# One reciprocal for both softmaxes, and the third batch's tokens issued ahead of the dense weights

**Trace summary.** How to read it: one execution, slowest core, us unless ns; L and a number is a source line. 1 busy time by engine, 2 the same in 40 slices (tenths; PEclk the granted TensorE clock), 3 DMA queues, 4 the chain that set the end, 5 groups by cost and what they waited for, 6 DMA issues and landing times.

```text
span 1774.5 us, 24194 instructions
## 1 busy us (share of the span) xinstructions
PE 1756.0 (99%) x8617; PEld 1437.8 (81%) x8617; DVE 1133.1 (64%) x1595; ACT 552.5 (31%) x854; POOL 741.7 (42%) x430
## 2 busy tenths in 40 slices
PE   7999999999999999999999999999999999999999
PEld 3887878778888888888888888888888888888887
DVE  6555555557866666666656667766666666666665
ACT  6333334532222223232222224223323223223231
POOL 3100001834444444444444456545545545545541
PEclk9999999999999999999999999999999999999999
DMA  6101020011111111111111111211111111111111
GB/s 244 48 1 48 0 83 1 1 37 36 48 48 48 48 47 47 35 42 40 47 47 47 47 47 47 101 48 48 47 54 64 47 47 47 47 59 59 47 47 59
DMA packets 26688, 89.29 MB, mean 50 GB/s; under 512 B 3088, under 2 KB 3088, under 8 KB 25872
## 3 DMA queue, kind: packets, MB, share of 16 engines
q1 hardware_dynamic: 26640, 88.63, 14.2%
HBM read 84.16 MB, written 4.46 MB: 50 GB/s over the span
## 4 chain that ended last, share of the span: by engine, by line
PE 97%; DVE 1%; DMA 1%; ACT 1%; issue 0%; POOL 0%; SPq 0%; POOLq 0%
PE bank L1417 13%; PE bank L1419 13%; PE bank L1418 13%; PE bank L1401 11%; PE bank L1402 11%; PE bank L1403 11%; PE bank L1363 3%; PE bank L1365 3%; PE bank L1364 3%; PE bank L1347 2%; PE bank L1349 2%; PE bank L1348 2%; DMA xT<-xT 1%; PE bank L1436 1%; PE bank L1336 1%; PE bank L1435 1%
## 5 line engine op out<-in xcount | busy, mean ns | idle before, releaser
L1089 DVE SCALAR_TENSOR_TENSOR yacc<-bank,gate_now,yacc 128x512 f32<-128x512 f32 x500 | 375.0, 750 | 248.6 <-PE bank L1419 247.7
L508 POOL TENSOR_TENSOR experts_w_even<-experts_w_even_whole,experts_w_even 128x1024 fp32r<-128x1024 f32 x96 | 231.2, 2409 | 251.3 <-ACT experts_w_even L779 212.6
L508 POOL TENSOR_TENSOR experts_w_odd<-experts_w_odd_whole,experts_w_odd 128x1024 fp32r<-128x1024 f32 x96 | 231.9, 2416 | 218.3 <-ACT experts_w_odd L779 168.4
L793 ACT ACTIVATE experts_hidden<-experts_hidden_whole 128x512 fp32r<-128x512 f32 x192 | 121.4, 632 | 540.6 <-DVE experts_hidden_whole L1149 287.4
L508 POOL TENSOR_TENSOR experts_w_even_whole<-experts_w_even_whole 128x256 f32<-128x256 f32 (+1 forms) x96 | 102.5, 1068 | 340.7 <-DMA experts_w_even_whole<-e 328.2
L1115 DVE SCALAR_TENSOR_TENSOR experts_hidden<-experts_hidden_whole,experts_hidden 128x512 fp32r<-128x512 f32 x192 | 235.2, 1225 | 0.7 <-ACT experts_hidden L793 0.7
L1417 PE MATMUL bank<-experts_w_odd,experts_hidden 128*128 128x512 f32 x512 | 199.5, 390 | 0.1
L1417 PE MATMUL bank<-experts_w_even,experts_hidden 128*128 128x512 f32 x512 | 199.4, 390 | 0.0
L1419 PE MATMUL bank<-experts_w_odd,experts_hidden 128*128 128x512 f32 x512 | 199.2, 389 | 0.0
L1419 PE MATMUL bank<-experts_w_even,experts_hidden 128*128 128x512 f32 x512 | 199.2, 389 | 0.0
L1418 PE MATMUL bank<-experts_w_even,experts_hidden 128*128 128x512 f32 x512 | 199.2, 389 | 0.0
(11 more groups left out here) (166 smaller groups left out, 3025.1 us busy)
## 6 DMA issues: line engine op xcount, KB each, us to landing
experts_w_even_whole<-e SPq DMA_DIRECT2D x64, 512.0 KB, 3.2
experts_w_odd_whole<-e SPq DMA_DIRECT2D x64, 512.0 KB, 3.2
st<-w SPq DMA_DIRECT2D x32, 256.0 KB, 4.6
xT<-xT SPq DMA_DIRECT2D x8, 512.0 KB, 9.2
xn<-xn SPq DMA_DIRECT2D x4, 1024.0 KB, 8.0
out<-yacc SPq DMA_DIRECT2D x9, 256.0 KB, 2.0
out<-yacc SPq DMA_DIRECT2D x2, 1024.0 KB, 4.7
sT<-sT SPq DMA_DIRECT2D x1, 256.0 KB, 2.6
```

The lines of the kernel that those rows point to most:

```text
L508: return nc.gpsimd.tensor_tensor(out, a, b, ALU.subtract)
L793: nc.scalar.activation(hidden(g, i, j, 0), src, ACT.Relu).then_inc(s_hi, 1)
L1089: last = v.scalar_tensor_tensor(yacc[:, t], src[:], gcur[:, i:i + 1], yacc[:, t], ALU.mult, ALU.add)
```

**Timings so far.**

- median of 3 runs: 1775.28 us (1774.94 to 1775.36)
- profiled execution: 1776.34 us, span 1774.5 us
- busy: TensorE matmul: 1756.0 us, 99%
- busy: VectorE: 1133.1 us, 64%
- busy: ScalarE: 552.5 us, 31%
- busy: GpSimd: 741.7 us, 42%
- TensorE, slices of 1/40 of the span: 7 tenths in the first, 9 (90% or more) in all others
- DMA: 244 GB/s in the first slice, 50 GB/s over the span

**Reference program.**

```
scores  = scale * x @ state.T       ; a  = softmax(scores)  ; xread = a @ state     # first softmax
scores2 = scale * state @ x.T       ; a2 = softmax(scores2) ; sread = a2 @ x        # second softmax
# each softmax: subtract the maximum of the row, exp, divide by (sum + 1e-9)
# x: 4 batches, 8 heads, 512 tokens, 64; state: 32 rows per head
attn = concatenate([xread, sread])                       # 2304 tokens of 512
h = attn @ w_in ; x = (h - tanh(h)) @ w_out              # dense, 2048 hidden
# then 8 gated experts of 1024 hidden, gates by eight Sinkhorn steps
```

**Modification.**

- The sums of both softmaxes stand side by side in one buffer of 17 columns (16 of the first, 1 of the second), two buffers deep. One addition and one reciprocal work on all 17, after both exps; one semaphore tells GpSimd that they are ready.
- The third batch's xT is issued after the first two batches' tokens, ahead of the first dense weights (1 MB). Its xn and the fourth batch's tokens follow these, and the second dense weights (1 MB) come last.
- On ScalarE, the copy of the state reads stands ahead of m_hi instead of behind it, and the first piece of w2 is split after the last state tokens instead of after group 4.

```diff
 sync:
             sp.dma_start(sT[:], sT_d).then_inc(s_sT_in, 16)
-            load_xT_group(0, 0)
-            load_xT_group(0, 1)
-            sp.dma_start(xn[:, 0], xn_d[0]).then_inc(s_xn[0], 16)
-            load_x(1)
+            for b in range(2):
+                load_xT(b)
+                load_xn(b)
+            load_xT(2)
             for s in range(HF):
                 load_w1(0, s)
+            load_xn(2)
+            load_xT(3)
+            load_xn(3)
             for s in range(HF):
                 load_w2(0, s)
-            for b in range(2, B):
-                load_x(b)
 gpsimd:
-                pool.wait_ge(s_r2, i + 1)
-                nc.gpsimd.tensor_tensor(e2[:, i % 2], e2[:, i % 2], r2[:, i:i + 1].broadcast_to([P, S]),
+                pool.wait_ge(s_r, i + 1)
+                nc.gpsimd.tensor_tensor(e2[:, i % 2], e2[:, i % 2], r12[:, i % 2, 4 * ST:].broadcast_to([P, S]),
                                         ALU.mult).then_inc(s_a2, 1)
-                pool.wait_ge(s_r1, i + 1)
                 e1 = a1[:, i % 2].rearrange("p t (h n) -> p (t h) n", n=NS)
-                nc.gpsimd.tensor_tensor(e1, e1, r1[:, i % 2].unsqueeze(2).broadcast_to([P, 4 * ST, NS]),
+                nc.gpsimd.tensor_tensor(e1, e1, r12[:, i % 2, 0:4 * ST].unsqueeze(2).broadcast_to([P, 4 * ST, NS]),
                                         ALU.mult).then_inc(s_a1, 1)
 scalar:
                 if i + 2 < G:
                     exp2(i + 2)
+                sread_copy(i)
                 if i - 1 in PIECES_AT:
                     m_hi(0, *PIECES_AT[i - 1])
-                sread_copy(i)
                 if i + 1 < G:
                     probs2_T(i + 1)
 ...
                 if i + 2 < G:
                     exp1(i + 2)
-                if i == HF:
-                    w2_hi(0, 0)
             state_tokens(G - 1)
+            w2_hi(0, 0)
 vector:
-            def reciprocal2(i):
+            def reciprocals(i):
+
+                dve.wait_ge(s_e1, i + 1)
+                own(v.reduce_sum(r12[:, i % 2, 0:4 * ST], a1[:, i % 2].rearrange("p t (h n) -> p (t h) n", n=NS), X_AX))
                 dve.wait_ge(s_e2, i + 1)
-                own(v.tensor_scalar(r2[:, i:i + 1], r2[:, i:i + 1], EPS, None, ALU.add))
-                v.reciprocal(r2[:, i:i + 1], r2[:, i:i + 1]).then_inc(s_r2, 1)
-
-            def reciprocal1(i):
-                dve.wait_ge(s_e1, i + 1)
-                own(v.reduce_sum(r1[:, i % 2], a1[:, i % 2].rearrange("p t (h n) -> p (t h) n", n=NS), X_AX))
-                own(v.tensor_scalar(r1[:, i % 2], r1[:, i % 2], EPS, None, ALU.add))
-                v.reciprocal(r1[:, i % 2], r1[:, i % 2]).then_inc(s_r1, 1)
+                own(v.tensor_scalar(r12[:, i % 2], r12[:, i % 2], EPS, None, ALU.add))
+                v.reciprocal(r12[:, i % 2], r12[:, i % 2]).then_inc(s_r, 1)
 ...
                 if i + 2 < G:
                     shift1(i + 2)
-                    reciprocal2(i + 2)
                 if i + 3 < G:
                     maxima2(i + 3)
                 if i + 2 < G:
-                    reciprocal1(i + 2)
+                    reciprocals(i + 2)
```

More of the change, by code:

```diff
@@ L154, in build @@
         nb2 = sb("nb2", [P, G])
-        r2 = sb("r2", [P, G])
         m1 = sb("m1", [P, 2, 4 * ST])
-        r1 = sb("r1", [P, 2, 4 * ST])
+        r12 = sb("r1_r2", [P, 2, 4 * ST + 1])
         share(end, end)
@@ L222, in build @@
         s_e2 = sem("exp2_ready")
-        s_r2 = sem("reciprocal2_ready")
         s_a2 = sem("probs2_ready")
@@ L228, in build @@
         s_e1 = sem("exp1_ready")
-        s_r1 = sem("reciprocal1_ready")
+        s_r = sem("reciprocals_ready")
         s_a1 = sem("probs1_ready")
@@ L387, in load_xT_group, with load_xT @@
                              xT_d[b, :, 2 * g:2 * g + 2]).then_inc(s_xT[2 * (b % 2) + g], 16)
-            def load_x(b):
+            def load_xT(b):
                 for g in range(2):
@@ L393, in load_x, with load_xn @@
                     load_xT_group(b, g)
+            def load_xn(b):
                 if b >= 2:
@@ L640, in exp2 @@
                 nc.scalar.activation(e2[:, i % 2], sT_ps[i % 2][:], ACT.Exp, bias=nb2[:, i:i + 1], scale=SCALE,
-                                     accum_out=r2[:, i:i + 1]).then_inc(s_e2, 1)
+                                     accum_out=r12[:, i % 2, 4 * ST:]).then_inc(s_e2, 1)
             def exp1(i):
@@ L935, in _ @@
                 shift1(i)
-                reciprocal2(i)
-                reciprocal1(i)
+                reciprocals(i)
             maxima2(2)
```

**Estimate beforehand.** TensorE was taken to bound the kernel almost everywhere except during attention. There the new loop, hiding gains of 2.06 and about 1.9 us, delays the dense stage 4 to 5 us: 1779.8 us, range 1776.8 to 1782.3.

**Outcome.** Run time stayed within half a per cent, up by 0.39%.

The changed kernel took 1783.86 us (median of 6 runs, 1781.05 to 1784.31), the kernel before 1775.32 us beside it (median of 6). The ratio on record is 1.0039, with a 95% interval of 1.0029 to 1.0049: slower by about 0.4%. These two medians alone would give 1.0048; beside the later runs the kernel before took 1776.63 and 1776.80 us, and against those the same median is 0.4% longer.

A forecast was written before the change was run, and what follows sets the result against it.

The forecast's parts named there:

- this mechanism: In attention, GpSimd's multiplication of the second softmax, formerly needing only its own sum, waits for the common reciprocal, so for exp1.
- a loop between iterations: In attention, one iteration's reciprocals hang on those of the one before; 5.4 us a turn, against 3.79 us before.
- the gains are small and hidden: In attention, 2.06 us of token wait and about 1.9 us of VectorE work saved, both hidden by the loop.
- wait for the tokens: TensorE's 2.06 us wait for the third batch's tokens, now issued ahead of 2 MB of weights; hidden by the loop.
- The pair of small VectorE instructions: One addition and one reciprocal of 128x1 fewer per iteration on VectorE, 0.31 us, about 1.9 us over six iterations.
- the sixth pair of reciprocals: Stepping the loop through attention, the sixth reciprocal on VectorE comes about 4 us late, the last one nearly that.
- the dense stage 4 to 5 us late: Behind attention, the first dense matmul starts 4 to 5 us later, shifting the whole rest.

**Why the prediction was right, and where it fell short.**

The main cause of the loss is one wait. GpSimd's multiplication of the second softmax, which needs only a sum that ScalarE leaves early, was held until the reciprocals of both softmaxes were made. With that wait alone added to a kernel of 1775.41 us, whose reciprocals stayed separate, it took 1785.06 us. The prediction had this mechanism; it made the loss too small, 4.5 us at its likeliest time of 1779.8 us, with 1782.3 us as the upper end of its range. The median is 1783.86 us, 1.6 us above that end, and the ratio on record, 1.0039, is a loss of 6.9 us.

- The prediction said that the wait closes a loop between iterations: reciprocals, multiplication, transposes, the next scores on TensorE behind them, their copy on ScalarE, exp1, and the next reciprocals. It held. It was worked out as 5.4 us from the durations of the kernel before; in the changed kernel the multiplications start 5.35 us apart, where an iteration without weight pieces had lasted 3.79 us (those with weight pieces had already taken 4.99 and 5.45). The chain of waits goes round this loop once in each iteration; between the scores copy and the sums it shows the maxima on VectorE, 0.69 us, which run beside exp1 and end 0.09 us after it. The prediction had named exp1 only; its sum held because most of it was one stretch of the old trace, read from end to end with the maxima inside it.
- The queues close the loop, not the data: the scores of group i + 3 need nothing of the probabilities of i + 1. The Trainium skill, "PSUM — Partial Sum Buffer", section "Engine vs sequencer instructions", has the queues of ScalarE, VectorE and GpSimd as strict FIFO and matmuls as starting in program order. The traces agree: with the next scores and their copy put ahead of the transposes and theirs, in the changed kernel, an iteration fell from 5.35 to 4.33 us and the time from 1783.86 to 1779.14 us, still 2.3 us above the kernel before beside it.
- Moving exp1 and the reciprocals forward instead brought 1783.13 us, no gain: the waits for probabilities fell from 9.4 to 1.8 us, but 5.8 us of waiting for the state tokens' copy came, behind the exp1 that had been moved. A loop that is cut by reordering one queue can close again over the next thing in that queue.
- The prediction said that the gains are small and hidden. They were: the new load order with the two copies moved, without the common reciprocals, took 1775.41 us against 1776.63 (0.9992, 0.9982 to 1.0001), 1.55 us earlier at the dense stage; with the loop there, TensorE had no wait for the tokens whichever way they were loaded. The pair of small VectorE instructions that the change saves lasts 0.31 us, but with the pair put back in the loop an iteration is only 0.05 us longer (5.40 against 5.35 us).
- The prediction had the sixth pair of reciprocals about 4 us late, the last one nearly that, and the dense stage 4 to 5 us late. In the profiled execution they were 3.41 (37.57 against 34.16), 3.71 (48.26 against 44.55) and 4.60 us late (54.44 against 49.84).
- What fell short is the step from there to the time, which took the dense stage's delay in this kind of execution for the whole loss. The profiled execution, 1781.05 us, is the fastest of six; the other five took 1783.48 to 1784.31 us. The trace of one more execution, 1784.82 us, has the dense stage at 57.35 us with the loop still at 5.35. Its multiplication for the third group's second softmax starts at 23.51 us, already 1.64 us later than in the profiled execution, behind matmuls at start-up that took 1.93 us in place of 1.06. The tail, from the last multiplication to the dense stage, is 7.12 us in place of 5.84: TensorE had waited 2.06 us for that multiplication, the granted clock fell to 0.50 (1.2 GHz), and matmuls of 1.09 us took 1.96. The prediction had no term for either, and so put its likeliest time, 1779.8 us, below even the best of the six. That the other five lost their time in the same two places is not shown by traces of theirs; their mean granted clock, 0.999 against 1.000, fits it.
- The Trainium skill, "Advanced Engine Details and Errata", section "Clock Domains", has TensorE's array gated to 1.2 GHz when idle; by that rule the matmuls behind a wait can take twice as long. The traces agree in part: the clock fell behind this wait in three of the four traces that have it with the full loop (the fourth is the profiled execution, where it stayed at 1.00 behind the same 2.06 us). In the kernel before TensorE waited 2.06 us too, for the third batch's tokens, and the clock stayed at 1.00 behind it, so the length of the wait alone doesn't decide.

What stays open: why the clock falls in one execution and not in the next, where the 0.9 us behind the start of the dense stage went in the slower one, and why the long matmuls at start-up last until 18.8 us in one trace and 11.2 us in another of the same kernel.

**What to carry to other kernels.**

Before two results are joined under one semaphore, ask what each releases and how far apart they come: here 0.3 us of small instructions an iteration was saved, and a release that had come 1.7 us ahead of the other (the two multiplications of one group started at 29.02 and 30.70 us) was tied to the later one. Follow the released work through the in-order queues back to the next release; if it gets there, the sum along the way is the new period, and it can be worked out from the old trace (5.4 us here, 5.35 measured). It costs time only in iterations that were shorter than that. When such a loop is cut by reordering, look at what else stands behind the instruction that is moved.

**What the runs showed of the hardware that was not expected.**

- A wait of 2.06 to 2.19 us on TensorE, ahead of some 4 us of small matmuls, was followed by a granted clock of 0.50 for about 3 us in three of four traces; in the fourth the clock stayed at 1.00. At 0.50 the matmuls of the weight pieces took up to 1.96 us in place of 1.09, of the state reads up to 1.08 in place of 0.65. In the kernel with the scores put ahead, the executions at a mean clock of 0.999 took about 2 us more than those at 1.000, 0.1% of a launch of 1.8 ms.
- The eight matmuls of a group's scores take 1.93 us at start-up and 1.06 us later, and the granted clock stands at 1.00 at start-up all the same. Where the chain of waits ran through them, 1.64 us were lost between two executions of one kernel.
